# Four weight-chunk low halves moved from GpSimd to VectorE, between the attention steps of the first batch

## The chip, the cores and the metric

One core of one Trainium2 chip. The metric is the device time of one execution in microseconds (us), lower is better. The engines are called as the profile calls them: PE (TensorE matmul), PEld (TensorE weight load), DVE (VectorE), ACT (ScalarE), POOL (GpSimd), SP (SyncE, which here only issues DMAs).

## What is computed

Attention for 2 batches, 8 heads, 576 positions and head size 64, then a gated MLP, then a mixture of 8 experts, everything in float32:

```
out_up    = attention on q, k, v averaged over groups of 4 positions, each row repeated 4 times
out_local = attention in which position i sees only |i - j| < 4
x = heads joined (out_up + out_local)                 # 1152 x 512
g = x @ w_gate;  x = (silu(g) * (x @ w_val)) @ w_out  # 1536 hidden
P = exp(x @ moe2_w_gate), rows and columns normalised 8 times
out = sum over e of P[:, e] * (relu(x @ w1[e]) @ w2[e])   # 8 experts, 1024 hidden
```

## The kernel before, in words

**Products of two halves.** A large product is made in three matmuls per tile of 128 rows: each float32 operand is split into a high half (a cast to fp32r) and a low half (operand minus high half, again fp32r), and high x high, high x low and low x high are summed (`accumulate`, L855). So each weight chunk of 128 x 1024 that a DMA brings into a slot of `raw` needs a cast by ACT into `ring_hi` (L460, counted on semaphore `w_hi`) and a subtraction into `ring_lo` (counted on `w_ready`). There are four slots (`SLOTS`). A slot of `raw` is loaded again once its low half was made. All later chunks get their low half from DVE (`chunk`, L640 to L644, through the helper `lo`, L581). The first four, n = 0 to 3, get it from POOL (L409 to L412).

**Attention of the first batch.** It is cut into 14 units (`BATCH`): four averaged ones (u = 0 to 3) and ten local ones (u = 4 to 13; a tile of 120 query rows, the last of 96, by half of the heads). The loop `for s in steps` is written out by hand and the same on PE, ACT and DVE; work of several units stands in each step:

- PE (L989 to L1003): scores of unit s (L876, L882), transposes of unit s-1 (L896), values of unit s-2 (L927), transposes of the result of unit s-3 (L944). From s = 14 on the first two MLP items stand between (`item_gate`, `item_value`; L855).
- ACT (L462 to L470): copy of the transposed unit s-1 (L439), exponential of unit s (L426), high half of the result of unit s-3 (L449), and in steps 7 to 10 the cast of chunk s-7 (L460).
- DVE (L656 to L666): low half of the result, `x_lo`, of unit s-4 (L638, helper L581), maximum and subtraction of unit s (`shift`, L588 and L592), sum with the averaged result of unit s-3 (L623), normalisation of unit s-2 (L603, L605, L609).

So for a local unit u the chain is scores (PE), `shift` (DVE), exponential (ACT), transposes (PE), copy (ACT), values (PE), normalisation (DVE), transposes (PE), sum (DVE), high half (ACT), low half (DVE). Each engine takes its instructions in the written order.

**POOL.** It sets masks, then for the four halves of v runs `sum_values` (L384 from `v4` to `v4`, L388 from `v4` to `vd`, after the DMA of `v4`), then the four low halves (L411), then `sum_queries` for the second batch (L400, L403, after the loads of the second batch), and much later clears `acc`.

**SP.** Queues of loads in a written order: after the first batch's q, k, v come the first four weight chunks, the rest of `v4` (each waits for `v_sum`), then the second batch's q and k (they wait until the scores of all 14 units were made, L309), then chunks 4 to 7 (each waits on `w_ready`, L303), then the second batch's v windows.

**After it.** The MLP of the first batch runs with the second batch's attention units between its matmul groups (`second_batch`), then the MLP of the second batch, then the experts.

Of the kernel before, what the change touches and what calls it, by code (L numbers as in the profile page):

```python
# [18 lines left out]
F32 = mybir.dt.float32  # L19
F32R = mybir.dt.float32r  # L20
BF16 = mybir.dt.bfloat16
ALU = mybir.AluOpType
# [32 lines left out]
CH = 1024  # L55
SLOTS = 4
# [21 lines left out]
def build(nc, qT, kT, v, w_up, w_out, w1, w2, w_route, out):  # L78
    ctx = ExitStack()
    with ctx:  # L80
        def sb(name, shape, dt=F32, stack=ctx):
            return stack.enter_context(nc.sbuf_tensor(name, shape, dt))

        def sem(name):
            return ctx.enter_context(nc.semaphore(name))
# [4 lines left out]
        ring_hi = sb("ring_hi", [P, SLOTS, CH], F32R)  # L90
        ring_lo = sb("ring_lo", [P, SLOTS, CH], F32R)
        raw = sb("raw", [P, SLOTS, CH])
# [42 lines left out]
        w_hi = sem("w_hi")  # L135
        w_ready = sem("w_ready")
# [78 lines left out]
        def bank(u):  # L215
            return 4 * (u % 2) if UNITS[u][0] == 0 else 0
# [12 lines left out]
        def shape(u):  # L229

            _, kind, i, _ = UNITS[u]
            return (SDC, SD) if kind == "down" else (TILES[i][1], KW)
# [10 lines left out]
        def is_unit(u):  # L243

            return 0 <= u < BATCH
# [4 lines left out]
        W_STEP = 7  # L250
# [105 lines left out]
        @block.gpsimd  # L356
        def _(pool):

            nc.gpsimd.memset(ident[:], 0.0).then_inc(zeroed, 1)
            nc.gpsimd.memset(mask[:], 0.0).then_inc(zeroed, 1)  # L360
            nc.gpsimd.memset(vw[:, :, :, D:V1], 1.0).then_inc(setup, 1)

            nc.gpsimd.memset(vd[:, :, :, D:V1], float(POOL)).then_inc(setup, 1)
            pool.wait_ge(zeroed, 2)
            nc.gpsimd.affine_select(out=ident[:], in_=ident[:], compare_op=ALU.not_equal, fill=1.0, base=0,
                                    pattern=[[-1, P]], channel_multiplier=1).then_inc(masked, 1)
            for m, off in enumerate(OFFSETS):

                nc.gpsimd.affine_select(out=mask[:, m, :], in_=mask[:, m, :], compare_op=ALU.is_ge, fill=MASKED,
                                        base=off + POOL - 1, pattern=[[-1, KW]],  # L370
                                        channel_multiplier=1).then_inc(masked, 1)
            pool.wait_ge(masked, 1 + len(OFFSETS))
            for m, off in enumerate(OFFSETS):

                nc.gpsimd.affine_select(out=mask[:, m, :], in_=mask[:, m, :], compare_op=ALU.is_ge, fill=MASKED,
                                        base=POOL - 1 - off, pattern=[[1, KW]],
                                        channel_multiplier=-1).then_inc(setup, 1)
            nc.gpsimd.tensor_copy(ident_b[:], ident[:]).then_inc(setup, 1)

            def sum_values(c):  # L380

                b, hh = divmod(c, 2)
                pool.wait_ge(v4_load, 16 * QC * (c + 1))
                nc.gpsimd.tensor_tensor(v4[:, :, 0:2], v4[:, :, 0:2], v4[:, :, 2:4], ALU.add).then_inc(v_sum, 1)  # L384
                pool.wait_ge(v_sum, 2 * c + 1)
                if b > 0:
                    pool.wait_ge(o_ready, (b - 1) * BATCH + DOWNS)
                nc.gpsimd.tensor_tensor(vd[:, :, hh * HALF:(hh + 1) * HALF, 0:D],  # L388
                                        v4[:, :, 0, :].rearrange("p c (h d) -> p c h d", h=HALF),
                                        v4[:, :, 1, :].rearrange("p c (h d) -> p c h d", h=HALF),  # L390
                                        ALU.add).then_inc(v_sum, 1)

            def sum_queries(hh, n, src, dst, load):

                at = slice(2 * hh, 2 * hh + 2)
                pool.wait_ge(load[hh], 32)
                if n:
                    pool.wait_ge(pooled, 4 + n)
                pairs = src[:, at].rearrange("p a (s r) -> p a s r", r=2)
                nc.gpsimd.tensor_tensor(half[:], pairs[:, :, :, 0], pairs[:, :, :, 1], ALU.add).then_inc(halved, 1)  # L400
                pool.wait_ge(halved, n + 1)
                pairs = half[:].rearrange("p a (s r) -> p a s r", r=2)
                nc.gpsimd.tensor_tensor(dst[:, at], pairs[:, :, :, 0], pairs[:, :, :, 1],  # L403
                                        ALU.add).then_inc(pooled, 1)

            for c in range(B * 2):
                sum_values(c)

            for n in range(SLOTS):  # L409
                pool.wait_ge(w_hi, n + 1)  # L410
                nc.gpsimd.tensor_tensor(ring_lo[:, n, :], raw[:, n, :], ring_hi[:, n, :].bitcast(F32),  # L411
                                        ALU.subtract).then_inc(w_ready, 1)  # L412
            for n in range(4):
                sum_queries(n // 2, n, *((qt, qd, q_load) if n % 2 == 0 else (kt, kd, k_load)))
            pool.wait_ge(logits_ready, 1)
            nc.gpsimd.memset(acc[:], 0.0).then_inc(acc_done, DOWN_BANKS)
# [161 lines left out]
        def _(dve):  # L578
            def lo(dst, src, hi):

                return nc.vector.tensor_tensor(dst, src, hi.bitcast(F32), ALU.subtract)  # L581

            def shift(u):

                dve.wait_ge(s_ready, u + 1)
                n, k = shape(u)
                m = mx[0:n, u % 2, :].rearrange("p (j i) -> p j i", j=2)
                nc.vector.tensor_reduce(m, scores(u), AX.X, ALU.max).then_inc(max_done, 1)  # L588
                dve.wait_ge(max_done, u + 1)
                if u >= 2:  # L590
                    dve.wait_ge(t_ready, u - 1)
                nc.vector.tensor_tensor(e_t[0:n, u % 2, :, 0:k].rearrange("p (j i) k -> p j i k", j=2), scores(u),  # L592
                                        m.unsqueeze(3).to_broadcast([n, 2, 2, k]), ALU.subtract).then_inc(shifted, 1)

            def normalise(u):

                dve.wait_ge(o_ready, u + 1)
                n, _ = shape(u)
                o = ps[0:n, bank(u) + O_BANK, 0:HALF * V1].rearrange("p (h d) -> p h d", h=HALF)
                r = rs[0:n, u % 2, :]  # L600

                eps = EPS if UNITS[u][1] == "local" else POOL * EPS
                nc.vector.tensor_scalar(r.unsqueeze(2), o[:, :, D:V1], eps, None, ALU.add).then_inc(eps_done, 1)  # L603
                dve.wait_ge(eps_done, u + 1)
                nc.vector.reciprocal(r, r).then_inc(r_ready, 1)  # L605
                dve.wait_ge(r_ready, u + 1)
                if u >= 2:
                    dve.wait_ge(xt_ready, u - 1)
                nc.vector.tensor_tensor(xo[0:n, u % 2, :].rearrange("p (h d) -> p h d", h=HALF), o[:, :, 0:D],  # L609
                                        r.unsqueeze(2).to_broadcast([n, HALF, D]), ALU.mult).then_inc(xo_ready, 1)  # L610
# [18 lines left out]
            def result(u):  # L629

                b, kind, i, hh = UNITS[u]
                if kind == "down":
                    return
                n, l = shape(u)[0], index(u)
                t0 = b * S + TILES[i][0]
                at = (slice(None), slice(2 * hh, 2 * hh + 2), slice(t0, t0 + n))
                dve.wait_ge(a_hi_ready, l + 1)
                lo(x_lo[at], xs[:, l % 2, :, 0:n], x_hi[at]).then_inc(a_ready, 1)  # L638

            def chunk(n, cols):  # L640

                dve.wait_ge(w_hi, n + 1)
                at = (slice(None), n % SLOTS, slice(0, cols))
                lo(ring_lo[at], raw[at], ring_hi[at]).then_inc(w_ready, 1)  # L644
# [11 lines left out]
            for s in steps:  # L656
                if is_unit(s - LO_LAG):
                    result(s - LO_LAG)
                if is_unit(s):
                    shift(s)  # L660
                if is_unit(s - X_LAG):
                    add_downsampled(s - X_LAG)
                if is_unit(s - O_LAG):
                    normalise(s - O_LAG)
                if s == 0:
                    pool_queries(1)  # L666
            dve.wait_ge(route_hi_ready, 1)
# [515 lines left out]
```

## Time and profile before

| | us |
|---|---|
| median of 3 runs | 1145.95 |
| lowest, highest | 1142.34, 1147.57 |
| profiled execution, span from its first to its last instruction | 1144.3 |
| PE busy | 1128.9 |
| DVE busy | 444.1 |
| ACT busy | 307.8 |
| POOL busy | 38.3 |

Of the profiled execution the span is given and not the launch around it. In a table by stretch, PEclk is the granted TensorE clock as a share of 2.4 GHz. A line of a timeline has the start in us, the duration in us, engine, line, operation, output and input with their shapes, the count, and in brackets how long the engine was idle before and which instruction ended that. A duration includes the time in which an instruction has been started and cannot go on.

### The profile page before, as it was taken

To read this page: it belongs to the slowest core of one execution; us is meant where nothing else is said; L and a number is where in the kernel's file an instruction comes from. 1 tells how busy PE (TensorE), PEld (TensorE's weight loads), DVE (VectorE), ACT (ScalarE), POOL (GpSimd) and SP (SyncE) were. 2 spreads that over 40 slices of the span, in tenths; PEclk is the share of its full clock that TensorE was granted. 3 is DMA by queue.
4 is the path that set the end of the run, shared out by engine and by line. 5 is a ranking of instruction groups with operands and counts; after the bars stand their busy time and mean duration, and the time that the engine had idled before them with its cause. 6 is when DMAs were issued, how large, how long until landed. Compare 5 with 4: busy or idle time off the path is not lost.

```text
span 1144.3 us, 16116 instructions
## 1 busy us (share of the span) xinstructions
PE 1128.9 (99%) x6578; PEld 1040.5 (91%) x6578; DVE 444.1 (39%) x797; ACT 307.8 (27%) x519; POOL 38.3 (3%) x37
## 2 busy tenths in 40 slices
PE   8899999999999999999999999999999999999998
PEld 5789999999999988988998898899899889989987
DVE  4766665556534722331432233143123314413311
ACT  2337754444333311320330132033022203302200
POOL 3430000000001000000000000000000000000000
PEclk7669999999999999999999999999999999999999
DMA  7252112222230220120201012020101202100001
GB/s 198 87 192 84 44 56 66 78 74 74 74 111 19 75 74 12 63 74 1 73 0 73 18 55 73 0 73 20 54 35 38 73 0 73 41 33 0 0 30 52
DMA packets 30222, 64.95 MB, mean 57 GB/s; under 512 B 12396, under 2 KB 14700, under 8 KB 30188
## 3 DMA queue, kind: packets, MB, share of 16 engines
q1 hardware_dynamic: 30188, 64.47, 17.2%
q8 instruction: 24, 0.39, 0.1%
q14 instruction: 10, 0.08, 0.0%
HBM read 62.10 MB, written 2.36 MB: 56 GB/s over the span
## 4 chain that ended last, share of the span: by engine, by line
PE 96%; DVE 1%; issue 1%; DMA 1%; ACT 0%; SPq 0%
PE ps L855 89%; PE ps L927 2%; PE ps L882 2%; PE ps L932 1%; PE ps L896 1%; DMA qt<-qT 1%; PE ps L944 1%; PE ps L876 0%; PE ps L907 0%; PE ps L1081 0%; DVE mx L588 0%; SPq L297 0%; PE ps L1104 0%; DVE xs L623 0%; DVE e_t L592 0%
## 5 line engine op out<-in xcount | busy, mean ns | idle before, releaser
L855 PE MATMUL ps<-x_hi,ring_hi 128*128 128x384 f32 (+1 forms) x1152 | 374.7, 325 | 1.0 <-DVE gated L687 0.6
L855 PE MATMUL ps<-x_lo,ring_hi 128*128 128x384 f32 (+1 forms) x1152 | 370.3, 321 | 0.0
L855 PE MATMUL ps<-x_hi,ring_lo 128*128 128x384 f32 (+1 forms) x1152 | 370.3, 321 | 0.0
L551 ACT ACTIVATE h_hi<-ps 128x384 fp32r<-128x384 f32 x192 | 94.5, 492 | 592.4 <-PE ps L855 592.4
L855 PE MATMUL ps<-w_hi,h_lo 128*128 128x512 f32 x576 | 224.2, 389 | 0.0
L855 PE MATMUL ps<-w_lo,h_hi 128*128 128x512 f32 x576 | 224.2, 389 | 0.0
L855 PE MATMUL ps<-w_hi,h_hi 128*128 128x512 f32 x576 | 224.1, 389 | 0.0
L855 PEld LDWEIGHTS ps<-x_hi,ring_hi 128*128 128x128 f32 x1152 | 216.9, 188 | 3.3 <-issue 2.2
L855 PEld LDWEIGHTS ps<-x_lo,ring_hi 128*128 128x128 f32 x1152 | 216.9, 188 | 0.3
L855 PEld LDWEIGHTS ps<-x_hi,ring_lo 128*128 128x128 f32 x1152 | 216.7, 188 | 0.0
L803 DVE SCALAR_TENSOR_TENSOR h_lo<-ps,h_hi 128x384 fp32r<-128x384 f32 x192 | 107.0, 557 | 237.2 <-ACT h_hi L551 237.2
L835 DVE SCALAR_TENSOR_TENSOR acc<-ps,prob_e,acc 128x512 f32<-128x512 f32 x72 | 54.0, 750 | 300.8 <-PE ps L855 300.8
L855 PEld LDWEIGHTS ps<-w_hi,h_lo 128*128 128x128 f32 x576 | 108.1, 188 | 22.6
L855 PEld LDWEIGHTS ps<-w_hi,h_hi 128*128 128x128 f32 x576 | 108.1, 188 | 22.2
L855 PEld LDWEIGHTS ps<-w_lo,h_hi 128*128 128x128 f32 x576 | 108.1, 188 | 22.2
L581 DVE TENSOR_TENSOR ring_lo<-raw,ring_hi 128x1024 fp32r<-128x1024 f32 (+1 forms) x68 | 77.1, 1159 | 36.4 <-ACT ring_hi L460 30.2
L855 PE MATMUL ps<-h_hi,ring_hi 128*128 128x288 f32 x192 | 58.5, 305 | 0.0
L855 PE MATMUL ps<-h_hi,ring_lo 128*128 128x288 f32 x192 | 56.7, 295 | 0.0
L855 PE MATMUL ps<-h_lo,ring_hi 128*128 128x288 f32 x192 | 56.5, 294 | 0.0
L581 DVE TENSOR_TENSOR w_lo<-raw,w_hi 128x1024 fp32r<-128x1024 f32 x32 | 39.2, 1225 | 10.6 <-ACT w_hi L564 10.6
L460 ACT CAST ring_hi<-raw 128x1024 fp32r<-128x1024 f32 (+1 forms) x32 | 30.9, 967 | 25.2 <-PE ps L855 25.2
L685 DVE TENSOR_TENSOR gated<-ps,sig 128x288 f32<-128x288 f32 x48 | 21.9, 457 | 38.2 <-ACT sig L486 38.1
(100 smaller groups left out, 720.4 us busy)
## 6 DMA issues: line engine op xcount, KB each, us to landing
raw<-w SPq DMA_DIRECT2D x64, 512.0 KB, 3.6
raw<-w_up SPq DMA_DIRECT2D x24, 512.0 KB, 3.7
raw<-w_out SPq DMA_DIRECT2D x16, 384.0 KB, 2.9
vw<-v SPq DMA_DIRECT2D x10, 252.0 KB
qt<-qT SPq DMA_DIRECT2D x4, 576.0 KB, 5.1
kt<-kT SPq DMA_DIRECT2D x4, 576.0 KB, 6.1
v<-v SPq DMA_DIRECT2D x8, 288.0 KB
out<-acc SPq DMA_DIRECT2D x9, 256.0 KB, 2.0
```

The source lines that it names most:

```text
L460: nc.scalar.copy(ring_hi[:, n % SLOTS, 0:cols], raw[:, n % SLOTS, 0:cols]).then_inc(w_hi, 1)
L551: nc.scalar.activation(h2_hi[:, c, f, :], ps[:, j % UP_BANKS, 0:TC], ACT.Relu).then_inc(h2_hi_ready, 1)
L581: return nc.vector.tensor_tensor(dst, src, hi.bitcast(F32), ALU.subtract)
L685: nc.vector.tensor_tensor(g, ps[:, bank, 0:MC], t, ALU.mult).then_inc(silu_done, 1)
L803: nc.vector.scalar_tensor_tensor(out=h2_lo[:, c, f, :], in0=ps[:, j % UP_BANKS, 0:TC], scalar=0.0, in1=h2_hi[:, c, f, :].bitcast(F32), op0 ...
L835: nc.vector.scalar_tensor_tensor(out=acc[:, t, :], in0=ps[:, DOWN_BANK + t % DOWN_BANKS, :], scalar=prob_e[:, t:t + 1], in1=acc[:, t, :], ...
L855: done = nc.tensor.matmul(dst, a, b, start=first and n == 0, stop=last and n == len(terms) - 1)
L882: last = nc.tensor.matmul(dst[:, j, a, :], lhs[rows, 2 * hh + a, q0:q0 + n], rhs[rows, 2 * hh + a, k0:k0 + k], start=kind == "down" and a ...
L896: last = nc.tensor.transpose(ps[0:k, bank(u) + T_BANK, m * n:(m + 1) * n], e_t[0:n, u % 2, m, 0:k], ident[0:n, 0:n])
L927: last = nc.tensor.matmul(dst, pt[0:k, u % 2, m * n:(m + 1) * n], vw[:, i, HALF * hh + h, :], start=True, stop=True, skip_group_check=True)
L932: last = nc.tensor.matmul(dst, pt[0:n, u % 2, at:at + n], vd[:, kc, HALF * hh + h, :], start=kc == 0, stop=kc == QC - 1, skip_group_check= ...
L944: last = nc.tensor.transpose(ps[:, bank(u) + O_BANK, a * n:(a + 1) * n], xo[0:n, u % 2, a * P:(a + 1) * P], ident[0:n, 0:n])
```

## The change

POOL's loop over the four chunks is taken out. On DVE, at the end of each of the steps s = 8 to 11 (`W_STEP` is 7), `chunk(s - 8, CH)` is put in; it waits for ACT's cast of that chunk (`w_hi`), subtracts, and counts `w_ready`. Nothing else differs.

```diff
@@ gpsimd @@
             for c in range(B * 2):
                 sum_values(c)
 
-            for n in range(SLOTS):
-                pool.wait_ge(w_hi, n + 1)
-                nc.gpsimd.tensor_tensor(ring_lo[:, n, :], raw[:, n, :], ring_hi[:, n, :].bitcast(F32),
-                                        ALU.subtract).then_inc(w_ready, 1)
             for n in range(4):
                 sum_queries(n // 2, n, *((qt, qd, q_load) if n % 2 == 0 else (kt, kd, k_load)))
             pool.wait_ge(logits_ready, 1)
@@ vector @@
                     add_downsampled(s - X_LAG)
                 if is_unit(s - O_LAG):
                     normalise(s - O_LAG)
+                if W_STEP < s <= W_STEP + SLOTS:
+                    chunk(s - W_STEP - 1, CH)
                 if s == 0:
                     pool_queries(1)
             dve.wait_ge(route_hi_ready, 1)
```

## Rows read from the trace of the kernel before

**Rows 1.** The page: busy time by engine, and the chain that ended last by engine.

```profile
PE 1128.9 (99%) x6578; PEld 1040.5 (91%) x6578; DVE 444.1 (39%) x797; ACT 307.8 (27%) x519; POOL 38.3 (3%) x37
PE 96%; DVE 1%; issue 1%; DMA 1%; ACT 0%; SPq 0%
```

**Rows 2.** Busy time by stretch (columns in the first row).

```profile
core 0: us, PE busy (x) PEld busy (x) DVE busy (x) ACT busy (x) POOL busy (x), PEclk, DMA share, GB/s
24.00:41.00 17.00, 17.00 (x113) 14.75 (x111) 8.45 (x20) 4.92 (x12) 4.32 (x3) 0.50 0.63 184
48.40:52.00 3.60, 1.96 (x21) 1.60 (x20) 3.50 (x8) 1.77 (x4) 3.52 (x3) 0.97 0.00 0
52.00:59.20 7.20, 2.63 (x16) 2.00 (x15) 7.10 (x7) 1.20 (x4) 4.93 (x3) 0.50 0.00 0
73.00:75.50 2.50, 2.50 (x12) 2.50 (x11) 1.77 (x6) 0.39 (x1) 2.28 (x3) 0.50 1.00 405
75.50:81.00 5.50, 5.50 (x47) 5.50 (x46) 2.51 (x8) 2.23 (x5) 4.08 (x5) 0.98 1.03 397
```

**Rows 3.** Timeline of PE: the transposes of three neighbouring steps.

```profile
50.91 0.63 PE L896 MATMUL ps<-ident,e_t 120*126 120x120 f32 x4 [1.64 <-ACT e_t L426]
59.22 1.06 PE L896 MATMUL ps<-ident,e_t 120*126 120x120 f32 x4 [4.59 <-ACT e_t L426]
63.63 1.06 PE L896 MATMUL ps<-ident,e_t 120*126 120x120 f32 x4
```

**Rows 4.** Timeline of DVE over the same steps.

```profile
47.12 1.76 DVE L581 TENSOR_TENSOR x_lo<-xs,x_hi 128x240 fp32r<-128x240 f32 x1
48.81 0.67 DVE L588 TENSOR_REDUCE mx<-ps 120x4 f32<-120x504 f32 x1
51.17 6.03 DVE L581 TENSOR_TENSOR x_lo<-xs,x_hi 128x240 fp32r<-128x240 f32 x1
57.12 0.67 DVE L588 TENSOR_REDUCE mx<-ps 120x4 f32<-120x504 f32 x1
57.82 0.68 DVE L592 TENSOR_TENSOR e_t<-ps,mx 120x504 f32<-120x504 f32 x1
59.48 0.41 DVE L581 TENSOR_TENSOR x_lo<-xs,x_hi 128x240 fp32r<-128x240 f32 x1
```

**Rows 5.** Timeline of POOL.

```profile
46.26 2.36 POOL L384 TENSOR_TENSOR v<-v 72x1024 f32<-72x1024 f32 x1 [5.73 <-DMA v<-v]
48.70 1.31 POOL L388 TENSOR_TENSOR vd<-v 72x512 f32<-72x512 f32 x1
49.97 6.96 POOL L411 TENSOR_TENSOR ring_lo<-raw,ring_hi 128x1024 fp32r<-128x1024 f32 x3
60.47 2.36 POOL L411 TENSOR_TENSOR ring_lo<-raw,ring_hi 128x1024 fp32r<-128x1024 f32 x1 [3.54 <-ACT ring_hi L460]
```

**Rows 6.** Instructions of line 581 on DVE, of this form; ns min/median/max.

```profile
L581 DVE TENSOR_TENSOR w_lo<-raw,w_hi x32: 1217/1225/1229, 371.6 to 1060.2; 128x1024 fp32r<-128x1024 f32 x32
```

**Rows 7.** Timeline at the low clock: DVE, ACT and PE around one undisturbed step.

```profile
64.46 0.68 DVE L592 TENSOR_TENSOR e_t<-ps,mx 96x504 f32<-96x504 f32 x1
65.18 0.62 ACT L426 ACTIVATE e_t<-e_t 96x504 f32<-96x504 f32 x1
66.63 0.41 DVE L623 TENSOR_TENSOR xs<-ps,od 128x240 f32<-128x240 f32 x1 [1.50 <-PE ps L944]
68.03 0.90 PE L896 MATMUL ps<-ident,e_t 96*126 96x96 f32 x4
```

**Rows 8.** SP's queue: the loads that come after these steps.

```profile
69.95 1.94 SPq L304 DMA_DIRECT2D raw<-w_up  x4
98.03 7.89 SPq L304 DMA_DIRECT2D raw<-w_up  x3
```

**Rows 9.** The chain in order of time, at the first MLP groups.

```profile
73.34 2.72 PE ps L855 x12
76.88 1.61 PE ps L855 x12
```

## The prediction, made before the changed kernel ran

> **What bounds the kernel now.** I read the page first: PE is busy for 99% of the span and makes 96% of the chain that ended last; POOL, from which work is taken, is busy for 3% [rows 1]. So relieving POOL is worth nothing by itself, and more work on DVE (busy 39%) costs something only where PE waits for DVE. The place of the change is the attention of the first batch, so I read the stretches of the first 81 us next [rows 2], then the timelines of PE, DVE and POOL side by side.
>
> Between 48.4 and 59.2 us PE works 1.96 + 2.63 of 10.8 us: this is the one large hole near the change. PE has two waits there, 1.64 us ahead of 50.91 and 4.59 us ahead of 59.22, both for ACT's exponential of `e_t` [rows 3]; that waits for DVE's `shift`. On DVE nothing is computed in that time: one `x_lo` of 128x240 lasts 6.03 us, where another of the same shape lasts 0.41 us, and `shift` stands behind it and starts at 57.12 [rows 4]. What runs on POOL meanwhile are three of the four subtractions that the change removes, back to back from 49.97 to 56.93; an earlier `x_lo`, at 47.12, lasts 1.76 us and goes on when POOL's L384 ends at 48.62 [rows 4, 5]. So a DVE instruction with both inputs in SBUF is held while POOL runs one, and `shift`, which reads PSUM, isn't. The fourth subtraction (60.47) meets no such DVE instruction before 62.83, and costs nothing.
>
> A second effect: the granted clock is 0.97 (nearly all 2.4 GHz) in 48.4 to 52.0, and 0.50 (1.2 GHz) after PE's first pause, in 52.0 to 59.2 and still in 73.0 to 75.5; then 0.98 [rows 2]. A step of attention takes 4.41 us at 1.2 GHz (59.22 to 63.63) [rows 3].
>
> **What is removed.** The three POOL subtractions at 49.97 that hold the `x_lo` for 6.03 - 0.41 = 5.6 us. Also the fourth: 0.
>
> **What is added.** Four subtractions on DVE. Their price: 32 instructions of the same shape and helper took 1217 to 1229 ns [rows 6]; I take 1.22 us each, 4.9 us in all. The four on POOL took 2.3 us each (6.96 for three) [rows 5], and go. Where each stands:
>
> - Chunk 0, ahead of the `x_lo` that is started at 47.12. POOL's L384 holds it until 48.62, as it held that `x_lo`. The chunk's 1.22 us then come ahead of `x_lo` and `shift`, on the path: `mx` moves from 48.81 to 50.03, and the transposes from 50.91 to 50.91 + 1.22 = 52.13. PE's first wait grows from 1.64 to 2.86 us.
> - Who goes first at that point is the one thing that the trace doesn't show: POOL's L388 is now waiting when chunk 0 ends, and `x_lo` stands right behind the chunk. The nearest row is the long `x_lo` itself: it had waited since 51.17 and wasn't let in between POOL's three instructions, so an engine with its next instruction queued keeps its turn. I take 0 for this; the other end is L388's 1.3 us [rows 5]. Nothing of the first batch waits for this L388.
> - The Trainium skill (SBUF — State Buffer, Who interferes with whom) says that whoever starts first has the shared read port for the whole instruction and the other is blocked. The trace agrees that the loser waits, but by a turn of one instruction `x_lo` would have gone on at about 52.3 instead of 56.93. By that rule L388 could slip in ahead of `x_lo`, which is the rival below.
> - Chunk 1, ahead of the `x_lo` of 51.17, which is now about 1.22 later, 52.4: done at 53.6. `x_lo` takes 0.41 more, to 54.1 with the gaps between them. `shift` takes from 57.12 to 58.50 in the trace [rows 4], so 1.4 us: 55.5. The exponential takes 0.62 [rows 7], so the next transposes are ready at 56.2. PE, starting at 52.13 at the low clock, needs 4.41 us for its step and reaches them at 56.54. Hidden by 0.3 us, because PE is slow.
> - Chunks 2 and 3 at the low clock: in the undisturbed step, with 1.22 us more ahead of it, DVE's `e_t` would end at 66.36 instead of 65.14, still ahead of the next sum at 66.63; the exponential would end at 67.02 instead of 65.80, PE needs it at 68.03 [rows 7]. Cost 0. The cover is PE at 1.2 GHz. At 2.4 GHz it is gone: DVE's seven instructions of a step take 2.77 us without a pause (57.12 to 59.89) [rows 4] and would take 4.0, against some 2.2 us of work of PE, half of 4.41: then each chunk costs its 1.22 us.
>
> The new waits for `w_hi` are met: ACT casts each chunk in the step before. SP's loads of chunks 4 to 7 wait on `w_ready`, now counted by DVE by about 63 us; they are issued at 69.95 [rows 8], behind the loads that wait for the last scores. Those scores move with PE, and so do POOL's query sums. The refill of the slots is again waited for at 98 us. No DMA is added.
>
> **Sum at the transposes that stood at 59.22.** 59.22 - 56.54 = 2.7 us earlier. From there the steps are as before. What of that is left at the end hangs on the clock. It rose in the trace at 75.5, in the first dense MLP groups (L855) [rows 2]. Twelve of these took 2.72 us at (nearly all) the low level and 1.61 us at the high one [rows 9]. If the clock rises at the same moment, the 2.7 us that PE is ahead are spent on work that would have taken 2.7 x 1.61 / 2.72 = 1.6 us: gain 1.6. If it rises at the same place in the work: gain 2.7. Nothing shows which; I take the middle, 2.2. Behind that, PE is busy throughout 75.5 to 81.0 [rows 2], and what follows hangs on the first batch's units and moves with them; the experts don't change. Against the profiled execution: span 1144.3 becomes 1142.1. The launch around it isn't shown, so I set the same 2.2 against the median of the runs: 1145.95 - 2.2 = 1143.8. The profiled span is 1.65 below that median, inside its runs.
>
> **The rivals.**
>
> (A) The forecast: clock low until the MLP groups, as now. For it: PE's pause at 49.3 us, after which the clock fell, gets longer and not shorter. Chance 0.48.
>
> (B) The clock comes back earlier. The 4.59 us pause is gone, so PE works without a break from 52.13 on. In the trace the rise came 16.3 us after PE resumed at 59.22, but an earlier stretch shows 17 us of unbroken work of PE at 0.50 (24 to 41) [rows 2]. Sixteen us from 52.13 would be 68.4: then the 4.4 us of work that were left at the low level (before's 71.1 to 75.5) shrink to 2.6 us, gain 2.7 + 1.8 = 4.5 us, 1141.4. The far end is a clock that doesn't fall at all: DVE then sets the pace at 4.0 us in the two last chunk steps; the transposes at 68.03 now [rows 7] would come at 56.2 + 4.0 + 4.0 = 64.2, 3.8 us earlier, the twelve of L855 save 1.1 more, and the last unit's small matmuls perhaps 1: 5.9 us, 1140.0. Chance 0.27.
>
> (C) POOL's L388 gets in ahead of `x_lo`: `shift` another 1.28 us later, gain at the transposes 2.7 - 1.3 = 1.4 us, and 0.8 to 1.4 at the end: 1144.8. Chance 0.13.
>
> (D) Slower: the clock rises later than now. PE reaches the first MLP group earlier, and if the rise waits until the first two items are through, the other three groups of twelve cost 1.1 us more each and the last unit's values and transposes between them about 1: 4.3 against 2.7 gained, 1.6 us slower, 1147.5. It decides if L855 is still at the low level after its second group. Against it: 2.5 us of L855 were followed by the rise in the trace. Chance 0.07.
>
> (E) The change does not free the path: `x_lo` is held by something else, or other waits of the same step take its place: 1145.95. Against it: the other `x_lo` of this shape, at 59.48, took 0.41 us beside an idle POOL. Chance 0.05.
>
> **How the numbers follow.** About 0.5%, 5.7 us, is what a measurement of this kernel can tell from no change. A, C and E lie within it, also most of B (4.5 us); only B's far end reaches it. I give faster 0.15; the other side, D with a worse delay or a slow set of runs, 0.02; same 0.83. The range takes in B to its far end and C and E, and leaves D out: 1139.5 to 1146.5.
>
> **What would show it right or wrong.** In the profile after: no L411 on POOL, four DVE subtractions of 1.22 us between 47 and about 65 us, the first one longer (some 2.6 us, with its wait for L384 in it), no `x_lo` over 2 us between 50 and 60; PE's wait ahead of the transposes near 52 about 2.9 us, and no wait of over 1 us ahead of the next ones, at about 56.5. Two low steps 4.4 us apart follow in case A. Wrong in the working if chunk 1 makes PE wait (the 0.3 us of cover), if an `x_lo` behind chunk 0 lasts 1.7 us (C), or if the granted clock is 1.00 before 70 us (B). The forecast as a whole is wrong if the median lies over 5.7 us from that of before in either direction.

## The result, and the profile after

| | before | after |
|---|---|---|
| median of 16 runs each, us | 1146.09 | 1142.72 |
| lowest, highest, us | 1142.26, 1148.25 | 1141.52, 1145.23 |
| span of the profiled execution, us | 1144.3 | 1140.4 |

The ratio is 0.9975, with a 95% interval of 0.9965 to 0.9984: 2.9 us less by the ratio (1.8 to 4.0), 3.4 us by the medians. That is a real gain, smaller than the 0.5% that the prediction took as its bound. The forecast was 1143.8, 2.2 us less. Line numbers behind the removed loop are 4 lower after on DVE and ACT and 2 lower on PE (`x_lo` L577, `shift` L584 and L588, transposes L894, MLP L853).

First the stretches, with the columns and edges of [rows 2]; the fourth is only here.

```profile
24.00:41.00 17.00, 17.00 (x112) 14.86 (x111) 8.19 (x19) 5.13 (x12) 3.33 (x3) 0.50 0.71 187
48.40:52.00 3.60, 0.62 (x8) 0.43 (x8) 3.57 (x4) 0.09 (x1) 3.20 (x2) 0.95 0.00 0
52.00:59.20 7.20, 6.62 (x39) 6.06 (x40) 6.99 (x16) 4.65 (x8) 0.00 (x0) 0.55 0.01 2
59.20:68.00 8.80, 6.46 (x59) 5.30 (x56) 8.53 (x21) 4.12 (x9) 1.33 (x2) 0.85 0.49 172
73.00:75.50 2.50, 2.50 (x22) 2.50 (x21) 1.64 (x6) 0.64 (x3) 1.84 (x2) 1.00 1.02 376
```

The hole of PE is now in the first stretch alone: 0.62 of 3.60 us busy, where it was 1.96. In 52 to 59.2 PE works 6.62 instead of 2.63 us. The clock is back early (it rises at about 58.5; 0.85 on average in 59.2 to 68), and there PE is not busy throughout while DVE is (8.53 of 8.80).

The timeline of PE, transposes only, and below it the one of DVE, to compare with [rows 3] and [rows 4].

```profile
52.58 1.06 PE L894 MATMUL ps<-ident,e_t 120*126 120x120 f32 x4 [3.56 <-ACT e_t L422]
57.03 1.06 PE L894 MATMUL ps<-ident,e_t 120*126 120x120 f32 x4
60.21 0.63 PE L894 MATMUL ps<-ident,e_t 120*126 120x120 f32 x4
64.02 0.55 PE L894 MATMUL ps<-ident,e_t 96*126 96x96 f32 x4 [1.35 <-ACT e_t L422]
66.70 0.90 PE L894 MATMUL ps<-ident,e_t 96*126 96x96 f32 x4 [0.93 <-ACT e_t L422]
```

```profile
46.88 1.22 DVE L577 TENSOR_TENSOR ring_lo<-raw,ring_hi 128x1024 fp32r<-128x1024 f32 x1
48.01 2.55 DVE L577 TENSOR_TENSOR x_lo<-xs,x_hi 128x240 fp32r<-128x240 f32 x1
50.48 0.67 DVE L584 TENSOR_REDUCE mx<-ps 120x4 f32<-120x504 f32 x1
52.84 1.22 DVE L577 TENSOR_TENSOR ring_lo<-raw,ring_hi 128x1024 fp32r<-128x1024 f32 x1
53.98 0.40 DVE L577 TENSOR_TENSOR x_lo<-xs,x_hi 128x240 fp32r<-128x240 f32 x1
60.47 1.22 DVE L577 TENSOR_TENSOR ring_lo<-raw,ring_hi 128x1024 fp32r<-128x1024 f32 x1
```

POOL at the same place, for [rows 5]:

```profile
47.73 2.57 POOL L384 TENSOR_TENSOR v<-v 72x1024 f32<-72x1024 f32 x1 [5.95 <-DMA v<-v]
50.37 1.31 POOL L388 TENSOR_TENSOR vd<-v 72x512 f32<-72x512 f32 x1
```

The 6.03 us `x_lo` is gone; one of 2.55 us is left, held by the value sum L384. The transposes are 1.7 us later than before at the first row (52.58 against 50.91), 2.2 us earlier at the second (57.03 against 59.22), 3.4 at the third (60.21 against 63.63) and 4.0 at the fourth (64.02 against 68.03). From there the 4 us stay: the spans differ by 3.9 us. So in these two profiles the whole gain is made between 52 and 64 us. The waits of 1.35 and 0.93 us are new; before, PE waited for nothing there.

### The profile page after: what moved, and what is told of

Read it like the earlier page. It is cut to its first block, busy times and chain, and to the rows that moved or that the text cites. A ratio compares the mean times of both kernels' runs of the same rounds, so it can differ in the third digit from the quotient of the medians.

```text
span 1140.4 us, 16116 instructions
## 1 busy us (share of the span) xinstructions
PE 1125.3 (99%) x6578; PEld 1037.0 (91%) x6578; DVE 442.8 (39%) x801; ACT 307.7 (27%) x519; POOL 29.2 (3%) x33
## 3 DMA queue, kind: packets, MB, share of 16 engines
HBM read 62.10 MB, written 2.36 MB: 57 GB/s over the span
## 4 chain that ended last, share of the span: by engine, by line
PE 96%; DVE 2%; DMA 1%; ACT 1%; issue 0%; SPq 0%
PE ps L853 90%; PE ps L880 1%; PE ps L925 1%; PE ps L930 1%; PE ps L894 1%; DMA qt<-qT 1%; PE ps L942 0%; PE ps L905 0%; PE ps L874 0%; PE ps L1079 0%; DVE x_lo L577 0%; DVE mx L584 0%; DVE e_t L588 0%; ACT e_t L422 0%; DVE xs L619 0%
## 5 line engine op out<-in xcount | busy, mean ns | idle before, releaser
L853 PE MATMUL ps<-x_hi,ring_hi 128*128 128x384 f32 (+1 forms) x1152 | 374.7, 325 | 1.0 <-DVE gated L685 0.6
L853 PE MATMUL ps<-x_hi,ring_lo 128*128 128x384 f32 (+1 forms) x1152 | 370.5, 322 | 0.0
L853 PE MATMUL ps<-x_lo,ring_hi 128*128 128x384 f32 (+1 forms) x1152 | 370.4, 322 | 0.0
L853 PE MATMUL ps<-w_hi,h_lo 128*128 128x512 f32 x576 | 224.2, 389 | 0.0
L853 PE MATMUL ps<-w_lo,h_hi 128*128 128x512 f32 x576 | 224.2, 389 | 0.0
L853 PE MATMUL ps<-w_hi,h_hi 128*128 128x512 f32 x576 | 224.1, 389 | 0.0
L853 PEld LDWEIGHTS ps<-x_hi,ring_hi 128*128 128x128 f32 x1152 | 216.8, 188 | 3.3 <-issue 2.2
L853 PEld LDWEIGHTS ps<-x_lo,ring_hi 128*128 128x128 f32 x1152 | 216.9, 188 | 0.3
L853 PEld LDWEIGHTS ps<-x_hi,ring_lo 128*128 128x128 f32 x1152 | 216.8, 188 | 0.0
L853 PEld LDWEIGHTS ps<-w_hi,h_lo 128*128 128x128 f32 x576 | 108.1, 188 | 22.4
L853 PEld LDWEIGHTS ps<-w_lo,h_hi 128*128 128x128 f32 x576 | 108.1, 188 | 22.4
L853 PEld LDWEIGHTS ps<-w_hi,h_hi 128*128 128x128 f32 x576 | 108.2, 188 | 22.1
L577 DVE TENSOR_TENSOR ring_lo<-raw,ring_hi 128x1024 fp32r<-128x1024 f32 (+1 forms) x72 | 82.0, 1163 | 36.1 <-ACT ring_hi L456 30.0
L853 PE MATMUL ps<-h_hi,ring_hi 128*128 128x288 f32 x192 | 58.5, 305 | 0.0
L853 PE MATMUL ps<-h_hi,ring_lo 128*128 128x288 f32 x192 | 56.7, 295 | 0.0
L853 PE MATMUL ps<-h_lo,ring_hi 128*128 128x288 f32 x192 | 56.5, 294 | 0.0
L577 DVE TENSOR_TENSOR w_lo<-raw,w_hi 128x1024 fp32r<-128x1024 f32 x32 | 39.2, 1225 | 10.6 <-ACT w_hi L560 10.6
```

What stands on the lines that cost most here:

```text
L853: done = nc.tensor.matmul(dst, a, b, start=first and n == 0, stop=last and n == len(terms) - 1)
```

## The experiments

Every kernel ran beside the kernel before on the same chip. In the first four the median of before was 1146.1, in the next four 1146.0, in the last two 1145.8. Behind a time the brackets hold the lowest and the highest run, behind a ratio (to the kernel before) its 95% interval. In most runs the difference by the medians is larger than that by the ratios, so both are given where it matters. A line `...` in a diff stands for lines left out.

**e1_none: nobody makes the low halves.**

```diff
+            nc.gpsimd.memset(ring_lo[:].bitcast(F32), 0.0).then_inc(setup, 1)
+            pool.wait_ge(setup, len(OFFSETS) + 4)
...
             for n in range(SLOTS):
                 pool.wait_ge(w_hi, n + 1)
-                nc.gpsimd.tensor_tensor(ring_lo[:, n, :], raw[:, n, :], ring_hi[:, n, :].bitcast(F32),
-                                        ALU.subtract).then_inc(w_ready, 1)
+                nc.gpsimd.memset(ring_lo[:, n, 0:2].bitcast(F32), 0.0).then_inc(w_ready, 1)
```

> The four low halves are not made at all (cleared once by POOL's memset at the start, so x_hi x w_lo is left out for the first four chunks); POOL only counts w_ready with a tiny memset. Theory 1 (the port: DVE's x_lo is held while POOL reads SBUF, and shift stands behind it): no x_lo over 3 us; only the value sums (L384) can still hold one for 1.4 to 2.6 us; no 1.22 us pieces on DVE; transposes that stood at 59.22 before and 57.03 after come at 54 to 56; median 2 to 5 us under the changed kernel, 1138 to 1141. Rival 2 (the gain of the change came from w_ready or from relieving POOL, and DVE's four subtractions are hidden): same as the changed kernel within 0.5 us, 1142.7.

Measured: 1138.63 (1135.58 to 1139.56), ratio 0.9955 (0.9927 to 0.9983). In its profile (span 1133.9) no `x_lo` lasts over 0.9 us, and PE's waits at the transposes sum to 1.8 us. Both removed, hold and work, the kernel is 7.5 us faster by the medians and 5.2 by the ratio. The change brought 3.4 and 2.9 of that. The 4.1 (2.3 by the ratio) between them are what DVE's added work costs, with its collision with the value sum and with what both do to PE's clock. By the ratios this difference isn't resolved, as the two intervals overlap; the single runs, though not made side by side, speak for it: the slowest of e1 (1139.56) is faster than the fastest of the change (1141.52). Theory 1 holds, rival 2 falls. Transposes of two neighbouring steps in e1:

```profile
54.62 0.63 PE L898 MATMUL ps<-ident,e_t 120*126 120x120 f32 x4 [0.28 <-ACT e_t L428]
57.31 0.63 PE L898 MATMUL ps<-ident,e_t 120*126 120x120 f32 x4 [0.23 <-ACT e_t L428]
```

**e2_pool_spaced: POOL keeps the work, one subtraction behind each `x_lo`.**

```diff
                 pool.wait_ge(w_hi, n + 1)
+                pool.wait_ge(a_ready, 3 + n)
                 nc.gpsimd.tensor_tensor(ring_lo[:, n, :], raw[:, n, :], ring_hi[:, n, :].bitcast(F32),
```

> The kernel before, POOL's four subtractions kept, but subtraction n waits for a_ready 3 + n, so each starts just behind one x_lo and runs beside DVE instructions that read PSUM. Theory 1: no x_lo over 3 us, at most the value sums hold one for up to 2.6 us; no work added to DVE; 1138 to 1141, so under the changed kernel. Rival (POOL's subtractions slow PE or DVE by their presence, or w_ready comes late): no gain over before, 1146, or slower as w_ready for the first MLP items is late.

Measured: 1138.84 (1134.10 to 1145.58), ratio 0.9954 (0.9933 to 0.9975). POOL's timeline and, below, DVE's `x_lo` in between:

```profile
51.90 2.37 POOL L412 TENSOR_TENSOR ring_lo<-raw,ring_hi 128x1024 fp32r<-128x1024 f32 x1 [1.71 <-DVE x_lo L582]
54.67 2.36 POOL L412 TENSOR_TENSOR ring_lo<-raw,ring_hi 128x1024 fp32r<-128x1024 f32 x1 [0.41 <-DVE x_lo L582]
57.44 2.35 POOL L412 TENSOR_TENSOR ring_lo<-raw,ring_hi 128x1024 fp32r<-128x1024 f32 x1 [0.41 <-DVE x_lo L582]
```

```profile
46.94 2.12 DVE L582 TENSOR_TENSOR x_lo<-xs,x_hi 128x240 fp32r<-128x240 f32 x1
54.03 0.49 DVE L582 TENSOR_TENSOR x_lo<-xs,x_hi 128x240 fp32r<-128x240 f32 x1
56.81 0.49 DVE L582 TENSOR_TENSOR x_lo<-xs,x_hi 128x240 fp32r<-128x240 f32 x1
```

The same 9.4 us of POOL work as before, and it costs next to nothing: a subtraction of 2.36 us fits between two `x_lo` that are 2.78 us apart (54.03 to 56.81), while DVE reads PSUM. The value sum L384, which e2 doesn't move, still holds the first of these `x_lo` for 1.7 us. So neither POOL's work nor its amount was the trouble, but that it stood in front of `x_lo`. By the medians this is 3.9 us faster than the change; the intervals of the two ratios overlap a little.

**e3_pool_spaced_values: the last value sum spaced too.**

```diff
                 pool.wait_ge(v4_load, 16 * QC * (c + 1))
+                if c == 3:
+                    pool.wait_ge(a_ready, 2)
...
                 pool.wait_ge(v_sum, 2 * c + 1)
+                if c == 3:
+                    pool.wait_ge(a_ready, 3)
...
                 pool.wait_ge(w_hi, n + 1)
+                pool.wait_ge(a_ready, 4 + n)
```

> As e2_pool_spaced, and the last value sum too: L384 waits for a_ready 2, L388 for 3, the subtractions for 4 + n. Theory 1: no x_lo over 0.6 us between 44 and 62 us, PE waits under 0.5 us a step, the steps at 2.7 us each, DVE-bound, and the granted clock stays at 1.00 from its rise on, so the transposes at 59.22 before come at about 52; median 8 to 13 us under before, 1133 to 1138. If the clock falls all the same: 1138 to 1141.

Measured: 1138.18 (1134.97 to 1139.37), ratio 0.9936 (0.9915 to 0.9957), whose interval lies below that of the change. No `x_lo` from 43 to 65 us lasts over 0.5 us, as expected. The expected 1133 to 1138 was missed by 0.2 us, and the time fell into the range named for the other case, that the clock falls all the same (1138 to 1141). In this profile it does fall, to 0.50 from about 64.5 to 68 us, and before that it comes late: it is still 0.50 up to 54 us, while PE is busy throughout. So the transposes that stood at 59.22 come at 56.05 and not at about 52; the step behind them lasts 2.8 us, as expected.

```profile
45.00:48.40 3.40, 3.40 (x22) 3.07 (x20) 1.81 (x7) 1.80 (x4) 0.00 (x0) 0.50 0.07 17
48.40:52.00 3.60, 3.60 (x20) 3.04 (x18) 1.99 (x4) 1.71 (x3) 2.35 (x1) 0.50 0.01 2
52.00:59.20 7.20, 6.91 (x61) 5.99 (x61) 6.16 (x19) 5.13 (x9) 3.54 (x2) 0.84 0.00 0
```

**e4_values_late: the changed kernel without the last value sum in its way.**

```diff
                 pool.wait_ge(v4_load, 16 * QC * (c + 1))
+                if c == 3:
+                    pool.wait_ge(shifted, BATCH)
```

> The changed kernel, but POOL's last value sum (L384, L388) waits until the last shift of the first batch. Theory 1: the x_lo behind chunk 0, 2.55 us in the changed kernel, falls to 0.4; PE's wait ahead of the transposes falls from 3.56 to about 1.4 us (one subtraction of 1.22 on DVE is left in it); PE's clock then possibly doesn't fall at about 52 us; median 2 to 6 us under the changed kernel, 1137 to 1141. Rival (the wait there is DVE's own added work): wait stays over 3 us, 1142.7.

Measured: 1141.48 (1140.15 to 1144.47), ratio 0.9967 (0.9953 to 0.9982), 1.2 us under the change by the medians, where 2 to 6 us (1137 to 1141) had been expected: a miss by 0.5 us. Its ratio lies within the interval of the change, so e4 isn't resolved from it. The hold is gone (no `x_lo` from 44 to 65 us lasts over 0.41 us), and what is left are DVE's own subtractions. PE's transposes:

```profile
53.29 1.06 PE L896 MATMUL ps<-ident,e_t 120*126 120x120 f32 x4
56.47 0.63 PE L896 MATMUL ps<-ident,e_t 120*126 120x120 f32 x4 [0.21 <-ACT e_t L424]
60.29 0.63 PE L896 MATMUL ps<-ident,e_t 120*126 120x120 f32 x4 [1.36 <-ACT e_t L424]
64.09 0.55 PE L896 MATMUL ps<-ident,e_t 96*126 96x96 f32 x4 [1.35 <-ACT e_t L424]
```

At the high clock a step with a subtraction in it lasts 3.82 us (56.47 to 60.29), and PE waits 1.36 us in it. In e1, without the subtraction, such steps are 2.69 us apart (54.62 to 57.31). The difference is 1.13 us, nearly the 1.22 us of the instruction. Chunk 0 (48.47 us here), ahead of the transposes at 53.29 and at the low clock, cost nothing. In this profile the clock rises only at about 54 us, so it doesn't show what chunk 0 alone costs at the high clock.

**e5_twice: each DVE subtraction made twice.**

```diff
-                    chunk(s - W_STEP - 1, CH)
+                    n = s - W_STEP - 1
+                    dve.wait_ge(w_hi, n + 1)
+                    lo(h1_lo[:, 4 + 2 * n:6 + 2 * n, :].rearrange("p f s -> p (f s)")[:, 0:CH],
+                       raw[:, n, :], ring_hi[:, n, :])
+                    chunk(n, CH)
```

> The changed kernel with each of DVE's four subtractions made twice (the first copy into an unused part of h1_lo). It asks what one DVE subtraction costs where the change put it. If they are on the path of PE at the high clock (as in the changed kernel's trace, steps of 3.82 us): each further 1.22 us costs up to 1.22, so plus 3 to 5 us over the changed kernel, 1146 to 1148, no gain left over before. If they are hidden, as the prediction had it for chunks 1 to 3: plus 1.2 us at most, under 1144.

Measured: 1147.23 (1146.65 to 1148.53), ratio 1.0013 (0.9999 to 1.0027). Doubling 4.9 us of DVE work costs 4.5 us, nearly all of it, and takes the whole gain. The work sits on the path. In its profile PE waits even at the low clock, where two subtractions no longer fit: 0.43, 0.47 and 0.47 us. Waits aren't all that is in the 4.5 us: the clock, at 0.50 from about 54 us, rises again only at 78, where after the change it was high from 58.5 to 65.3 and from 72 us.

**e8_memsets: POOL busy, but only writing.**

```diff
                 sum_values(c)
+            nc.gpsimd.memset(h1_lo[:, 4:12, :].bitcast(F32), 0.0)
+            nc.gpsimd.memset(h1_hi[:, 4:12, :].bitcast(F32), 0.0)
```

> The changed kernel, with POOL kept busy at the place where its subtractions stood by two memsets of 128x4608 into unused parts of h1 (about 4 us each, they only write). If DVE is held by POOL's reading of SBUF: no x_lo of over 1 us from 51 to 60 us and the time of the changed kernel, 1142.7 within 1 us. If any POOL instruction holds DVE: an x_lo of 4 to 8 us and 1146 or more.

**e9_pool_reads: POOL busy, reading SBUF.**

```diff
                 sum_values(c)
+            pool.wait_ge(ones_ready, 1)
+            for n in range(SLOTS):
+                pool.wait_ge(w_hi, n + 1)
+                spare = h1_lo[:, 4 + 2 * n:6 + 2 * n, :].rearrange("p f s -> p (f s)")[:, 0:CH]
+                src = ones[:].unsqueeze(1).to_broadcast([P, 8, P])
+                nc.gpsimd.tensor_tensor(spare.rearrange("p (a b) -> p a b", b=P), src, src, ALU.subtract)
```

> The changed kernel, with four POOL subtractions of 128x1024 that read the constant ones and write an unused part of h1_lo at the place of the old ones: POOL's load of before and DVE's load of the change together. If the port is what the change relieved: DVE's chunk subtraction or an x_lo is held for 5 to 7 us again and the kernel is slower than before by the DVE work that isn't hidden, 1147 to 1151. If the gain came from w_ready or from another effect of the data: 1142.7.

Measured: e8 1142.97 (1140.72 to 1145.88), ratio 0.9974 (0.9958 to 0.9991), the time of the changed kernel. e9 1151.09 (1148.13 to 1151.76), ratio 1.0038 (1.0024 to 1.0052), 8.4 us over the changed kernel by the medians and slower than before, at the upper end of what was expected (1151). In e8, POOL and then DVE:

```profile
51.63 3.93 POOL L409 MEMSET h_lo<- 128x4608 f32 x1
55.51 3.94 POOL L410 MEMSET h_hi<- 128x4608 f32 x1
```

```profile
54.24 1.22 DVE L579 TENSOR_TENSOR ring_lo<-raw,ring_hi 128x1024 fp32r<-128x1024 f32 x1
55.37 0.40 DVE L579 TENSOR_TENSOR x_lo<-xs,x_hi 128x240 fp32r<-128x240 f32 x1
58.05 1.22 DVE L579 TENSOR_TENSOR ring_lo<-raw,ring_hi 128x1024 fp32r<-128x1024 f32 x1
```

And in e9:

```profile
49.31 2.12 POOL L388 TENSOR_TENSOR vd<-v 72x512 f32<-72x512 f32 x1
51.39 3.74 POOL L414 TENSOR_TENSOR h_lo<-ones 128x1024 fp32r<-128x1024 f32 x2
58.67 1.97 POOL L414 TENSOR_TENSOR h_lo<-ones 128x1024 fp32r<-128x1024 f32 x1 [3.54 <-ACT ring_hi L462]
```

```profile
47.14 3.17 DVE L583 TENSOR_TENSOR ring_lo<-raw,ring_hi 128x1024 fp32r<-128x1024 f32 x1
50.23 5.17 DVE L583 TENSOR_TENSOR x_lo<-xs,x_hi 128x240 fp32r<-128x240 f32 x1
58.81 2.10 DVE L583 TENSOR_TENSOR x_lo<-xs,x_hi 128x240 fp32r<-128x240 f32 x1
```

In e8 DVE's subtraction and its `x_lo` take 1.22 and 0.40 us, at full speed, beside POOL's memsets. In e9 POOL reads a constant and nobody waits for what it makes, and the hold of 5 us is back, at the same place. So it is POOL's reading of SBUF, beside a DVE instruction with two SBUF inputs, and nothing in the data or in `w_ready`.

**e6_dve_late: DVE's subtractions in steps 13 to 16.**

```diff
-                if W_STEP < s <= W_STEP + SLOTS:
-                    chunk(s - W_STEP - 1, CH)
+                if BATCH - 1 <= s < BATCH - 1 + SLOTS:
+                    chunk(s - BATCH + 1, CH)
```

> The changed kernel, with DVE's four subtractions at the ends of steps 13 to 16 instead of 8 to 11, where DVE has fewer units to serve. Chunk 0 then makes PE's first MLP group wait for about 0.8 us. If the added DVE work on the path is what the change still costs: 1138 to 1140.5, near the kernel with spaced POOL work. If not: 1142 to 1143.

Measured: 1142.42 (1138.33 to 1146.19), ratio 0.9969 (0.9951 to 0.9987): no better than the change. Its profile shows why. The subtractions now meet POOL's query sums of the second batch:

```profile
65.85 1.72 DVE L577 TENSOR_TENSOR ring_lo<-raw,ring_hi 128x1024 fp32r<-128x1024 f32 x1
71.42 1.97 DVE L577 TENSOR_TENSOR ring_lo<-raw,ring_hi 128x1024 fp32r<-128x1024 f32 x1
```

and stand ahead of the first `gated`, for which PE waits 2.3 us in its MLP, where it was 0.6 us after the change. The expectation had looked only at chunk 0. In this profile the cost moved and didn't go. It is of a run of 1140.45, 2.0 us under the median of e6, so it need not show all that the slower runs paid.

**e7_shift_first and e10_spaced_shift_first: `shift` ahead of `x_lo` on DVE,** in the kernel before and in e2.

```diff
-                if is_unit(s - LO_LAG):
-                    result(s - LO_LAG)
                 if is_unit(s):
                     shift(s)
+                if is_unit(s - LO_LAG):
+                    result(s - LO_LAG)
```

> The kernel before with one swap on DVE: in each step shift (maximum and subtraction of unit s, from PSUM) goes ahead of the low half x_lo of unit s-4. POOL's subtractions stay. If the hold cost time because shift stood behind the held x_lo: PE's wait of 4.59 us for the exponential goes, but the held x_lo of about 6 us now delays the normalisation of unit s-2 and PE waits for that xo instead, some 1 to 3 us less in all: 1142.5 to 1145. If the order on DVE doesn't matter: 1146.

> The kernel with spaced POOL subtractions (e2_pool_spaced) and the same swap. With nothing held, each step is bound by DVE's own 2.68 us, so the order changes little: 1138.8 within 1 us. If the value sum's hold of x_lo (2.12 us in e2's trace) still cost: up to 1.5 us faster, 1137.3.

Measured: e7 1145.37 (1135.91 to 1146.06), ratio 0.9986 (0.9969 to 1.0003), which isn't resolved from no change, and above the expected range. Its profile has an `x_lo` of 5.22 us and two of 2.1 us, and PE's 4.59 us wait is replaced by one of 1.6 us ahead of the values. Yet the transposes that stood at 59.22 come at 59.45, for another reason: the clock, which in the profile before is at 1.00 from 45 to 51.9 us, is here 0.50 from 24 to about 75 us, so PE comes to the place later (transposes at 48.67 against 46.80) and needs longer behind it. The two profiles can't be compared by their waits, and this run doesn't show how much of the hold the order accounts for. e10 1138.34 (1133.58 to 1145.29), ratio 0.9947 (0.9925 to 0.9968): as e2, as expected.

## Why the prediction was right, and where it wasn't

**The mechanism** was right and is shown by e2, e8 and e9 together: a hold of `x_lo` by POOL's reading of SBUF, on PE's path. That it is on the path because `shift` stands right behind `x_lo` is read from the trace; e7, which was to test it, left it open. The forecast (2.2 us) is inside the measured interval of 1.8 to 4.0.

**Two terms of the sum were both too small, and their errors nearly cancelled.** That the forecast came out so near is in part luck. The hold: the working had 2.7 us at the transposes plus the 1.22 us of chunk 0 that it set against them, so 3.9 us, for taking the hold away alone. e1 and e2 give 7.3 to 7.5 us by the medians (5.2 to 5.3 by the ratios). The added DVE work: the working had 1.22 us, chunk 0 alone, and zero for the others. Against e1 it is 4.1 us by the medians (2.3 by the ratios, not resolved), with the collision and the clock in it, and e5's second copy costs 4.5.

**The step that failed is the clock**, case A. Chunks 2 and 3 were costed at nothing "at the low clock", and the text named the cover, PE at 1.2 GHz, and the price without it, steps of 4.0 us. In the profile after, the cover was gone: the clock rose at about 58.5 us. The chain of that profile runs on DVE without a break from 55.60 to 63.32 us, with chunk 2 (56.66) and chunk 3 (60.47) in it, and ends in PE's wait of 1.35 us. The 0.93 us ahead of the last transposes are no price of the chunks: in e1 the same place has a wait of 1.11. The clock after, by stretch:

```profile
52.00:59.00 7.00, 6.42 (x37) 5.86 (x38) 6.79 (x16) 4.65 (x8) 0.00 (x0) 0.54 0.01 2
59.00:65.00 6.00, 4.59 (x48) 3.80 (x47) 5.83 (x15) 2.77 (x6) 0.00 (x0) 1.00 0.21 46
66.00:72.00 6.00, 5.30 (x27) 5.30 (x28) 3.42 (x10) 1.78 (x4) 4.89 (x6) 0.50 1.02 419
72.00:74.00 2.00, 2.00 (x20) 2.00 (x19) 0.89 (x4) 0.35 (x1) 1.78 (x3) 0.97 1.03 414
```

This is rival B, with a turn that B did not have. The clock is at 2.4 GHz from 58.5 to 65.3 us, while DVE's steps are 3.81 us (60.21 to 64.02; predicted 4.0) and PE waits 1.35 us in one of them; then it falls again, and the first twelve MLP matmuls run at 1.2 GHz as before. B's 4.5 us come near the 3.9 us of this profile. That second fall costs too: these twelve take 2.89 us, and 1.59 in e1, whose clock stays up.

In the profiles the clock goes with the hold. In the three kernels that have an `x_lo` of 5 us or more it is low from 52 us or earlier until 75 us or later (before, e7; e9 to about 80). Of the nine without one, eight are at 1.00 in 59 to 60 us, and only e5, with its doubled work, is not. So, as far as one profile of each shows, removing the hold gives PE a faster clock, and the faster clock uncovers the work that was put on DVE.

**Chunk 0.** Expected: held by L384 until 48.6, PE's wait 2.86 us. In this profile the DMA of `v4` had landed later, so chunk 0 ran first, undisturbed (1.22 us at 46.88), L384 started at 47.73 and the `x_lo` behind it was held for its whole length. PE's wait is 3.56 us, and `shift` starts at 50.48 instead of 50.03. In e8, where L384 was first, chunk 0 was the one held, as the working had it, and took 1.94 us. The Trainium skill (SBUF — State Buffer, Who interferes with whom) says that issue order decides who blocks, not the shape of the operation; these two orders agree with it.

**Rival C**, as it was put, did not happen in the profile of the change: L388 came behind `x_lo`. But its mechanism did, with L384, which had been started at 47.73, while chunk 0 ran, and went ahead of the `x_lo` queued behind the chunk; and L388 gets in between two DVE instructions in e5, e8 and e9 (e8 below). The argument against it, that the engine with its next instruction queued keeps its turn, held for POOL and not for DVE. Here it cost little, as `shift` starts 0.45 us later than worked out. **Chunk 1** was hidden at the low clock, as worked out: transposes at 57.03 without a wait, predicted 56.54. **Rivals D and E** did not occur. The queues behind (SP's loads, the query sums) moved with PE, as said.

## What to carry to other kernels

Before moving work off GpSimd because VectorE stalls, see which of its instructions VectorE meets: three subtractions in a row, with both inputs in SBUF, held a short VectorE instruction for 5.6 us, a memset didn't at all. A wait that starts each GpSimd read just behind the VectorE instruction that it would hold (e2, e3) gave 7 to 8 us by the medians with no work moved; moving the work gave 3.4 (by the ratios 5.3 and 7.3 against 2.9). And work that is hidden beside small matmuls is hidden only at the clock at which you read the trace.

## What had not been expected of the hardware

**Turns at the port aren't even.** An `x_lo` that had waited since 51.17 was not let in between three POOL instructions in a row [rows 4, 5]; in e9 one waited 5.17 us through L388 and two more. It is let in where POOL has a pause of its own: the `x_lo` of 47.12 went between L384 and L388, which are 0.08 us apart, and so did this one after the change, between two query sums:

```profile
66.59 1.15 POOL L400 TENSOR_TENSOR half<-qt 128x576 f32<-128x576 f32 x1 [14.91 <-DMA qt<-qT]
67.81 0.71 POOL L403 TENSOR_TENSOR qd<-half 128x288 f32<-128x288 f32 x1
```

```profile
66.96 1.04 DVE L577 TENSOR_TENSOR x_lo<-xs,x_hi 128x240 fp32r<-128x240 f32 x1
```

The other way round POOL does get in between two adjacent DVE instructions. In e8:

```profile
48.62 1.94 DVE L579 TENSOR_TENSOR ring_lo<-raw,ring_hi 128x1024 fp32r<-128x1024 f32 x1
50.48 1.47 DVE L579 TENSOR_TENSOR x_lo<-xs,x_hi 128x240 fp32r<-128x240 f32 x1
```

```profile
49.56 2.13 POOL L388 TENSOR_TENSOR vd<-v 72x512 f32<-72x512 f32 x1
```

L388 (1.27 us alone) waits some 0.9 us for the chunk, then goes ahead of the `x_lo`, which takes 1.47 instead of 0.40 us.

**A busy PE is not a fast PE.** It was busy for all of 24 to 41 us in both kernels at a granted clock of 0.50 ([rows 2] and above), and in e3 to 54 us. At which moment of the same small matmuls the clock rises differs from profile to profile: it was at about 45 us (before, after), 49 (e2), 50 (e1, e8), 51 (e5), 54 (e3, e4) and 55 (e10), and in e7 it had not risen by 74, with nearly the same work of PE until 45 us. The spread among runs of one kernel goes with the clock: of the 28 runs of before beside the first four experiments, the 16 with a mean granted clock of 0.973 to 0.976 took 1145.21 to 1147.92 us, the 11 with 0.977 to 0.988 took 1139.11 to 1146.02, and the one with 0.992 took 1132.96. When in each run the clock rose is on record only for the profiled ones, so that the moment of the rise makes the spread is likely and not shown.
